# A split constant transfer, re-homed tiles and weights issued in another order in a fused attention, soft-MoE and feed-forward kernel

## The edit

The constants are laid out with the mask first and travel as two transfers: the mask (640 of 936 columns) in the old place, the rest behind the second pair of keys and queries. VectorE's first maximum waits for the mask alone. Behind the first scores stand three filler matmuls where there were two, and the one ahead of `fold(slots, ...)` is gone. SyncE issues w1's pieces 4 and 5 ahead of the rows of the last batch's first global unit (piece 5 waits until unit 4 has been weighed). A new tile `w2_front` (8 KB in each partition), in what was x, takes the first half of expert 4's w2 in one transfer, issued after `slot_in_ready`, so the loop over parts issues 14 transfers instead of 16. `slotT`, `soT` and `hidT1` move elsewhere, the last of them into the end of w_out's home, so that the last block of w_out waits for `slot_out_ready` 2.

```diff
--- before.py
+++ after.py
@@ -24,7 +24,7 @@
 
 
 C_ID, C_MASK, C_FOLD, C_SPREAD, C_EXP, C_SELC, C_SELP, C_ONE, C_OWN, C_ZERO, C_END = (
-    0, 128, 768, 800, 928, 930, 931, 932, 933, 935, 936)
+    640, 0, 768, 800, 928, 930, 931, 932, 933, 935, 936)
 
 
 def constants(scale):
@@ -96,7 +96,9 @@
         slabC = [C0 + 4 * SLAB * n for n in range(7)]
         mask_at = at[0] + 4 * C_MASK
         cst = place("cst", [P, C_END], F32)
+        phi_at = at[0]
         phi_sb = place("phi_sb", [P, 4, 32], F32)
+        xg_at = at[0]
         xg = [place(f"xg{n}", [P, D], F32) for n in range(2)]
         warm = place("warm", [P, 2], F32)
         region = at[0]
@@ -152,12 +154,14 @@
         at[0] = X0
         cTh = place("cTh", [P, NT * P], F32R)
         cT = place("cT", [P, NT * P], F32R)
+        at[0] = X0 + 4 * SLAB
+        w2_front = place("w2_front", [P, 4, DM], F32)
         slots = place("slots", [P, DM], F32)
-        slotT = place("slotT", [P, 4, 32], F32)
+        slotT = place("slotT", [P, 4, 32], F32, xg_at)
         hid = place("hid", [P, FE], F32)
-        hidT = [place(f"hidT{n}", [P, 8, P], F32) for n in range(2)]
+        hidT = [place("hidT0", [P, 8, P], F32), place("hidT1", [P, 8, P], F32, slabB[3] + 4 * SLAB - 32 * P)]
         so = slots
-        soT = place("soT", [P, 4, 32], F32)
+        soT = place("soT", [P, 4, 32], F32, phi_at)
         front = place("front", [P, DM], F32, mask_at)
         xT_last = place("xT_last", [P, 4, P], F32, mask_at)
 
@@ -236,7 +240,7 @@
 
 
 
-        const_loaded, phi_loaded = sem("const_loaded"), sem("phi_loaded")
+        mask_loaded, const_loaded, phi_loaded = sem("mask_loaded"), sem("const_loaded"), sem("phi_loaded")
 
 
         passed_by_dve = sem("passed_by_dve")
@@ -340,9 +344,10 @@
 
             keys(1, 0)
             queries(1, 0)
-            sp.dma_start(cst[:], const).then_inc(const_loaded, 16)
+            sp.dma_start(cst[:, 0:C_ID], const[:, 0:C_ID]).then_inc(mask_loaded, 16)
             keys(1, 1)
             queries(1, 1)
+            sp.dma_start(cst[:, C_ID:C_END], const[:, C_ID:C_END]).then_inc(const_loaded, 16)
             global_queries(1)
             sp.wait_ge(zeros_ready, 2)
             values(1, 0)
@@ -380,10 +385,11 @@
                 spread_global(i, 1)
 
             load_w1(sp, 3, w1_loaded, w1s[3][:])
-            spread_global(NB, 0)
             sp.wait_ge(scores_ready, U * (NB + 1))
             load_w1(sp, 4, w1_each_loaded[4], w1s[4][:])
+            sp.wait_ge(weighed_ready, U * NB + GQ[0] + 1)
             load_w1(sp, 5, w1_each_loaded[5], w1s[5][:])
+            spread_global(NB, 0)
             spread_global(NB, 1)
             load_w1(sp, 6, w1_each_loaded[6], w1s[6][:])
             for half in range(2):
@@ -392,11 +398,13 @@
                 sp.dma_start(w1s[7][:, c], w1[7, :, c]).then_inc(w1_each_loaded[7], 16)
             sp.wait_ge(front_in_ready, 1)
             load_w2(sp, 3, w2_loaded, w2s[3][:])
+            sp.wait_ge(slot_in_ready, 1)
+            sp.dma_start(w2_front[:], w2[4].rearrange("(p c) d -> p c d", c=8)[:, 0:4]).then_inc(w2_half_loaded[0], 16)
 
             for part in range(4):
                 c = slice(2 * part, 2 * part + 2)
                 sp.wait_ge(*((w1_part_used, part + 1) if part < 3 else (hidden_ready, 1)))
-                for e in range(4, NE):
+                for e in range(5 if part < 2 else 4, NE):
                     sp.dma_start(w2s[e][:, c], w2[e].rearrange("(p c) d -> p c d", c=8)[:, c]
                                  ).then_inc(w2_half_loaded[part // 2], 16)
 
@@ -408,6 +416,8 @@
                 load_win(n)
             sp.dma_start(wout[:, 0], w_out[:, 0]).then_inc(wout_first_loaded, 16)
             for first, last in ((1, 4), (4, 8), (8, 12), (12, NC)):
+                if last == NC:
+                    sp.wait_ge(slot_out_ready, 2)
                 sp.dma_start(wout[:, first:last], w_out[:, first:last]).then_inc(wout_loaded[first // 4], 16)
 
 
@@ -620,7 +630,7 @@
 
             wake_for_scores(1, 0, eT[0])
             scores(0)
-            stay_awake(2, 6, eT[0])
+            stay_awake(3, 6, eT[0])
             wake_for_scores(1, 2, eT[0])
             scores(2)
             pe.wait_ge(const_loaded, 16)
@@ -696,7 +706,6 @@
             slot_in(0, FRONT_BANK, *BLOCKS[0])
             slot_in(1, REST_BANK, *BLOCKS[1])
             pe.wait_ge(w1_loaded, 64)
-            stay_awake(1, 1, w1s[0][:, 0, :])
 
             def fold(src, src_ready, dst_banks, s):
 
@@ -751,6 +760,9 @@
                     mm = pe.transpose(cols(TURNED_BANK[g], P, P * c), hv[:, c, :], ident)
                 mm.then_inc(hiddenT_ready, 1)
 
+            def w2_rows(e, c):
+                return w2_front[:, c, :] if e == 4 and c < 4 else w2s[e][:, c, :]
+
             def second_layer(g, half):
 
                 if half == 0:
@@ -759,11 +771,11 @@
                 if g == 0:
                     pe.wait_ge(w2_loaded, 64)
                 else:
-                    pe.wait_ge(w2_half_loaded[half], 128)
+                    pe.wait_ge(w2_half_loaded[half], 128 if half else 112)
                 for c in range(4 * half, 4 * half + 4):
                     for j in range(4):
                         mm = pe.matmul(ps[32 * j:32 * j + 32, 5, :], hidT[g][:, c, 32 * j:32 * j + 32],
-                                       w2s[4 * g + j][:, c, :], start=(g == 0 and c == 0),
+                                       w2_rows(4 * g + j, c), start=(g == 0 and c == 0),
                                        stop=(g == 1 and c == 7))
                 if half:
                     mm.then_inc(slot_out_ready, 1)
@@ -1069,7 +1081,7 @@
             nc.vector.memset(vg[1][:], 0.0).then_inc(zeros_ready, 1)
             nc.vector.memset(den[:], 0.0).then_inc(memsets_done, 1)
             dve.wait_ge(memsets_done, 1)
-            dve.wait_ge(const_loaded, 16)
+            dve.wait_ge(mask_loaded, 16)
 
             def maxima(i, k):
                 dve.wait_ge(scores_ready, U * i + k + 1)
@@ -1135,6 +1147,8 @@
                         maxima(i + 1, k + 5 - U)
 
             for k in range(5):
+                if k == GQ[0]:
+                    dve.wait_ge(const_loaded, 16)
                 maxima(1, k)
             with dve.Fori(1, NB) as i:
                 batch(i, False)
```

## The computation

```python
# attention: global queries see everything, local ones the globals and a band of +-32
s_g = scale * q_g @ k_all.T;  out_g = softmax(s_g) @ v_all
s_l = concat([scale * q_l @ k_g.T, where(|i - j| <= 32, scale * q_l @ k_l.T, -1e9)])
out_l = softmax(s_l) @ v_all
x = concat([out_g, out_l])             # 4 * 544 = 2176 rows of 512
# soft mixture of experts
logits = x @ phi                       # (tokens, 32 slots)
slot_input = softmax(logits, over tokens).T @ x
for e in range(8):
    slot_out[e] = maximum(slot_input[e] @ w1[e], 0) @ w2[e]
y = softmax(logits, over slots) @ slot_out
# feed-forward
h = y @ w_in
out = (h - tanh(h)) @ w_out
```

## The kernel as it stood

| | us |
|---|---|
| median of 3 runs | 320.29 |
| lowest and highest run | 319.95 to 322.51 |
| the profiled execution: its own time | 319.94 |
| the profiled execution: its span | 318.1 |
| TensorE busy in the span | 307.5 (97%) |
| VectorE busy | 211.8 (67%) |
| ScalarE busy | 139.0 (44%) |
| GpSimd busy | 65.4 (21%) |
| hardware DMA queue, as a share of 16 engines | 57.5% |

### Profiler output for the unedited kernel

The page is one execution under the profiler, slowest core; times in us unless marked ns, Lnnn a source line. Parts: engine busy times, 40 slices in busy tenths (PEclk is TensorE's granted clock), DMA queues, the critical chain, the costliest instruction groups (busy, mean ns, idle before and its releaser), DMA issues.

```text
span 318.1 us, 7838 instructions
## 1 busy us (share of the span) xinstructions
PE 307.5 (97%) x2987; PEld 219.9 (69%) x2987; DVE 211.8 (67%) x443; ACT 139.0 (44%) x293; POOL 65.4 (21%) x62
## 2 busy tenths in 40 slices
PE   7899999999999999999998999999999999999995
PEld 3577777777777885334234888778888888888883
DVE  3888988988889566621258877475566656566672
ACT  1466666766666642111137554343324232532431
POOL 0533433434335001000007964000000000000000
PEclk9999999999999999999999999999999999999999
DMA  7999999999999699999999000030003000300202
GB/s 221 394 386 344 351 365 411 371 383 387 373 397 323 251 396 372 374 363 415 420 415 419 32 2 0 1 132 2 0 0 134 0 0 0 135 1 0 99 2 74
DMA packets 18032, 69.56 MB, mean 219 GB/s; under 512 B 4176, under 2 KB 5712, under 8 KB 14416
## 3 DMA queue, kind: packets, MB, share of 16 engines
q1 hardware_dynamic: 18000, 69.14, 57.5%
HBM read 64.41 MB, written 4.46 MB: 216 GB/s over the span
## 4 chain that ended last, share of the span: by engine, by line
PE 76%; DMA 8%; DVE 7%; issue 4%; SPq 1%; ACT 1%; POOL 1%; DVEq 0%; ACTq 0%; POOLq 0%; PEldq 0%
PE ps L834 18%; PE ps L837 18%; DMA win<-moe_w_in 6%; PE ps L540 6%; PE ps L585 5%; PE ps L737 4%; PE ps L809 4%; DVE sc L1089 3%; PE ps L577 3%; PE ps L556 3%; PE ps L596 2%; PE ps L531 2%; PE ps L550 2%; DMA cst<-consts 2%; PE ps L571 2%
## 5 line engine op out<-in xcount | busy, mean ns | idle before, releaser
L837 PE MATMUL ps<-wlo,gg 128*128 128x512 f32 x204 | 80.5, 395 | 0.0
L834 PE MATMUL ps<-whi,gg 128*128 128x512 f32 x204 | 80.3, 393 | 0.0
L1293 DVE SCALAR_TENSOR_TENSOR nt<-uu,ps 128x512 f32<-128x512 f32 (+2 forms) x80 | 48.4, 607 | 47.5 <-ACT uu L996 47.1
L996 ACT ACTIVATE uu<-ps 128x512 f32<-128x512 f32 (+2 forms) x80 | 42.9, 538 | 83.5 <-PE ps L809 77.0
L447 POOL TENSOR_TENSOR sc<-sc,mx 128x640 f32<-128x640 f32 x32 | 40.1, 1253 | 54.0 <-DVE mx L1094 54.0
L1304 DVE TENSOR_TENSOR gg<-nt,ps 128x512 fp32r<-128x512 f32 (+2 forms) x80 | 47.9, 601 | 0.1
L834 PEld LDWEIGHTS ps<-whi,gg 128*128 128x128 f32 x204 | 38.4, 188 | 8.8
L837 PEld LDWEIGHTS ps<-wlo,gg 128*128 128x128 f32 x204 | 38.3, 188 | 8.0
L1089 DVE TENSOR_TENSOR sc<-ps,cst 128x640 f32<-128x640 f32 x32 | 26.2, 820 | 7.1 <-PE ps L540 3.7
L809 PE MATMUL ps<-cT,Pst 128*128 128x512 f32 (+2 forms) x80 | 28.9, 362 | 0.1
L585 PEld LDWEIGHTS ps<-vv,eT 128*64 128x64 f32 x512 | 18.7, 136 | 13.4 <-issue 11.0
(11 more groups left out here) (130 smaller groups left out, 381.1 us busy)
## 6 DMA issues: line engine op xcount, KB each, us to landing
w<-moe_w SPq DMA_DIRECT2D x11, 2048.0 KB, 11.0
vv<-v_t SPq DMA_DIRECT2D x8, 1170.0 KB, 7.5
w<-moe_w SPq DMA_DIRECT2D x16, 512.0 KB, 11.0
kT<-k_t SPq DMA_DIRECT2D x16, 416.0 KB, 5.9
out<-oo SPq DMA_DIRECT2D x17, 256.0 KB, 2.2
qT<-q_t SPq DMA_DIRECT2D x16, 256.0 KB, 7.4
win<-moe_w_in SPq DMA_DIRECT2D x4, 1024.0 KB, 18.1
wout<-moe_w_out SPq DMA_DIRECT2D x3, 1024.0 KB, 22.7
```

The lines of the kernel that those rows point to most:

```text
L834: pe.matmul(o, g, hi, start=(c == 0), stop=False)
L837: mm = pe.matmul(o, g, lo, start=False, stop=(c == NC - 1))
L996: nc.scalar.activation(uu[c % 2][:, 0:width], cols(h_bank(i, c), width), ACT.Square, scale=(1.0 / 3) ** 0.5).then_inc(square_ready, 1)
L1293: nc.vector.scalar_tensor_tensor(out=nt[c % 2][:, 0:width], in0=uu[c % 2][:, 0:width], scalar=1.0, in1=cols(h_bank(i, c), width), op0=ALU. ...
```

## Expected

TensorE was taken to bound the kernel almost throughout, together with the one DMA queue between 102 and 168 us. Terms 0.5 + 0.1 - 0.1 gave about 0.5 us, so 319.7 us, range 318.8 to 320.7.

## Measured

Faster: a run takes 0.53% less time than it did.

| | before | after |
|---|---|---|
| median of 21 runs each, in turn on the same chip | 321.0 | 319.33 |
| lowest and highest | 319.41 to 326.06 | 317.92 to 320.92 |
| span of the profiled execution | 318.1 | 317.1 |
| its own time | 319.94 | 318.87 |

The ratio after/before is 0.9947, 95% interval 0.9928 to 0.9966: 0.5% faster, about 1.7 us (0.0053 * 320). The two profiled executions differ by 1.0 us only, and each lies a little under the median of its kernel.

The account below looks back on a forecast made before the run.

Parts of the forecast that it names:

- 8 KB home: Queue running dry at 133 us (0.65 busy): the early half of w2 fills the gap, 0.4 to 0.6 us for everything behind it.
- The cap: Before part_P, TensorE has only 0.78 us of idle time waiting for w_in's last block, which caps what faster transfers give.
- Weights ahead of global rows: From 102 us: pieces 4 and 5 start about 3 us sooner, piece 6 does not; the gap moves, gaining 0 to 0.2 us.
- The filler at the fold: Before the fold: the dummy ended at 129.30 us, slots were ready at 128.72; without it TensorE starts the experts 0.3 us sooner.
- The feared fall of the clock: Expert matmuls: without the dummy, TensorE's clock halves for some 4 us, about 323.5 us; slower by over 1% given 0.03.
- The start: At the kernel's start: mask perhaps 0.3 us sooner, but the third dummy ends at 10.35 to 10.45 us; 0 to 0.2 us lost.
- The last block of w_out: Its wait is over at about 161 us, before its turn in the queue, and costs nothing.

## Afterwards

### Why the time fell, and where the prediction was right and wrong

The prediction was 319.7 us, that is 0.6 us under the 320.29 known then, in a range of 318.8 to 320.7. The measured median is 319.33 us, inside, but beside it the kernel before had 321.0: the change is worth 0.53% (0.34 to 0.72%), about 1.7 us, and the forecast of 0.6 us (0.18%; its own sum says 0.5) was too small by a factor of about three. The direction and "within 1%" were right. That the time itself came within 0.4 us is in part luck: the three runs it started from lay 0.7 us under the later median, and a gain three times too small made up for it.

**The main cause is the 8 KB home**, the separate place that lets the first half of expert 4's second-layer weights load before the first layer has freed any memory. It was forecast so, but mis-sized. With the home alone the kernel took 319.69 us beside 320.52 (ratio 0.997, 0.9945 to 0.9996) and its span fell by 1.1 us, from 318.1 to 317.0. The prediction gave it 0.4 to 0.6 us, read from one stretch at 133 us in which the DMA engines were 65% busy. But the loads that wait for used parts of w1 left the queue short again and again until 142 us: at 140 to 141 us it moved 274 GB/s at a busy share of 0.97, and with the home 410 GB/s at 1.02. Over the stage this is 0.49 MB, or 1.2 us. The step that failed is that term: the holes were counted by the busy share and not by bytes, and only one of them was counted.

**The cap was read too low.** The prediction said that TensorE waits only 0.78 us for the last block of w_in ahead of the last `part_P`, the matmuls with that block, and that this caps the gain. That wait did vanish in the profiled execution. But an earlier block of w_in had held TensorE's weight loads up for 0.98 us, which the forecast did not count and which is gone too. Measured from the first transposes of the router, the last part_P began 1.5 us sooner (57.45 us against 58.94). Then another limit showed: TensorE waited 0.56 us for VectorE, and the first matmul of the feed-forward's main part began only 1.0 us sooner. The wait for w_in is not gone for good either. In a second execution of the same program 0.64 us of it remained, and in four of seven profiles of kernels with the home 0.37 to 0.75 us, so the two sides are about even now.

**Weights ahead of global rows: the gap moves, right; "0 to 0.2 us", at its lower end.** The idle stretch of the queue went from 103 to 107 us to 114 to 117 us, since the next piece of w1 still waits behind the last global rows. Nothing is gained: with the home in place, the old order took 319.32 us and the new one 319.25. Alone, the new order took 321.37 us beside 320.52 (ratio 1.0034, 1.0004 to 1.0063) and in a repetition 321.11 beside 320.69, with the last part_P 0.5 us later behind the router's first transposes than before. So alone it costs rather than gives. Why is not settled: 8 us behind the router's first transposes a little less data was left than before (23.05 and 23.08 MB against 23.21), and 40 us behind them 0.1 to 0.25 MB more.

**The filler at the fold: right.** The expert layers start 0.2 us sooner behind the router (forecast 0.3). Alone that is worth nothing, 320.59 beside 320.52, since w_in then decides. The feared fall of the clock did not come; it stayed at 1.00 in the profile. Such a fall is real nevertheless: with another piece of w1 put ahead of the last global rows, TensorE idled 2.85 us and got half its clock from 124 to 126 us.

**The start: wrong reason, small size.** The mask was to land 0.3 us sooner. VectorE's first masking moved from 7.71 to 7.66 us only, because there it waits for TensorE's first scores; in the kernel with the home alone, whose constants are not split, it was at 7.66 us too. The third filler was to end at 10.35 to 10.45 us and push the scores of unit 2 back by up to 0.2 us. It took 0.86 us, ended at 10.20 us and cost nothing: unit 2's scores began at 10.52 us instead of 10.57. Alone this part took 320.05 us beside 320.52, ratio 0.9982 with an interval (0.9953 to 1.001) that holds 1. What moved the attention was scatter: GpSimd's first operation lay between 8.8 and 11.6 us in twelve profiled executions, in two of one program at 9.89 and 8.79.

**The last block of w_out: right**, its wait cost nothing that shows.

**What stays open.** The home's 0.8 to 1.1 us leaves 0.6 to 0.9 us of the 1.7. By medians the home, the filler at the fold and the start alone gave -0.83, +0.07 and -0.47 us, together -1.23, and the three in one kernel, without the new order, took 319.32 us beside 320.69: -1.37. So these parts do add up within the noise; what doesn't fit is the order, which costs 0.4 to 0.85 us alone and nothing beside the home. The intervals of the parts are each about 0.5% wide, so only the home's part is shown, and the change without the home was not run.

The two profiles, 1.0 us apart, may hide a piece of the difference. In 20 of 105 runs of the kernel before the mean granted clock of TensorE was under 0.997, and these took 322.8 us on average; in none of 33 runs of the kernel after was it under 0.998. Without these runs the medians are 320.3 and 319.3 us. Where in the kernel the clock falls, which part of the change prevents it, and whether the fall is the cause or the companion of the longer time, no run shows: with the home alone it fell in 1 of 12 runs, with the filler or the start alone in 2 and 1, with the new order alone in 6 of 24, with all but the new order in 2 of 12.

It was argued that an exposed flag on GpSimd makes up part of the difference. With the cross-partition maximum taken out, the kernel before had a ratio of 1.0018 to itself (0.9983 to 1.0052), so at most 0.5 us of it, and nothing speaks for that.

### What to carry to other kernels

Count the holes of a saturated DMA queue in bytes, stretch by stretch, and not by its busy share: a stretch at 0.97 moved a third less than one at 1.02. Before you issue a transfer sooner, ask what the next one waits for, since a gap that only moves gives nothing, and ask what small transfer will now stand behind the large one. An early start is worth the most where a transfer waits for memory that other loads must first give back: 8 KB of spare room in each partition for one half of one expert (1 MB) did what reordering 4 MB could not. And when a kernel's runs scatter, compare the granted clock of all its runs: the profile of one good run may not show what the slower ones lose.

### What the runs showed that was not expected

- A small transfer behind a large one in the same queue cost TensorE twice: 8 KB rows issued behind 2 MB landed 7.5 to 9.0 us later, which gave 2.85 us of idle time and then the clock at half, 4.4 us together at the first expert layer of the profiled execution.
- Every fifth run of the kernel before had a mean granted clock under 0.997, and none of the kernel after.
- GpSimd's first arithmetic operation began 8.8 to 11.6 us into the span in the twelve profiled executions of programs that end with a cross-partition maximum, and at 1.20 us in both programs without that last maximum. These two still have the two earlier maxima. That the kind of operation a program ends with on GpSimd decides, through something left over from the execution before, would fit, but no run shows it. Ahead of the last maximum GpSimd stood idle for 5.8 to 6.4 us in all twelve, put down to issue. What happens in these times the profile doesn't show.
